# Attention: the hash bits of a pair of heads in one step of four column groups, and the place of its transposes

## The diff under test

For pairs 1 to 7 the bits come from one step of four matmuls, 32 columns of weights each, in the four column groups of 32 partitions: q and k, times the two halves of the sequence. The matmuls of pair 0 stay as they were. The bits of a pair then take 128 partitions x 384 columns in place of 768 columns, GpSimd scales half as many columns, and eight transfers of 12 rows x 384 columns place them, in place of four of 32 rows x 768 columns. The rows that no transfer writes any more are zeroed at the start. From pair 2 on the three transposes of a preparing step stand between S of tile u+2 and T of tile u, and no longer after T of tile u.

```diff
-NPREP = 6
+def npieces(pair):
+    return 5 if pair else 6
+NB2 = 2 * NBITS
 EARLY = 2
...
-    todo = [("prep", 1, k) for k in range(4, NPREP)]
+    todo = [("prep", 1, 4)]
     for u in range(NU):
         if u % (2 * per) == EARLY and u // (2 * per) + 2 < NPAIR:
-            todo += [("prep", u // (2 * per) + 2, k) for k in range(NPREP)]
+            todo += [("prep", u // (2 * per) + 2, k) for k in range(npieces(2))]
         if u + 2 < NU:
             steps.append(("S", u + 2))
+        G, n = divmod(u, per)
+        if G < NGRP - 1 and n in (2, 4) and todo and todo[0][2] < 4:
+            steps.append(todo.pop(0))
         steps.append(("T", u))
...
-        elif todo and (todo[0][1] == 1 or (todo[0][2] >= 4) == n % 2):
+        elif todo and todo[0][2] == 4 and n % 2:
             steps.append(todo.pop(0))
...
-NPLACED0, NPLACED = 4, 16
+NPLACED0, NPLACED = 4, 20
...
-    kbits = sb("kbits", [P, S], F32R)
+    kbits = sb("kbits", [P, HALF], F32R)
...
-        sp.wait_ge(*misc[("prep", pair, 5)][2])
+        sp.wait_ge(*misc[("prep", pair, 4)][2])
         if pair == 1:
-            sp.wait_ge(s_ze, 2)
+            sp.wait_ge(s_ze, 4)
         for h in range(2):
-            sp.dma_start(qB[64:96, i, h, :].bitcast(F32), bits[32 * h:32 * h + 32, :].bitcast(F32)).then_inc(s_pl[i], 16)
+            for half in range(2):
+                at = 32 * half + NB2 * h
+                sp.dma_start(qB[64:64 + NB2, i, h, half * HALF:(half + 1) * HALF].bitcast(F32),
+                             bits[at:at + NB2, 0:HALF].bitcast(F32)).then_inc(s_pl[i], 16)
         sp.wait_ge(s_kb, pair)
         for h in range(2):
-            sp.dma_start(kB[64:96, i, h, :].bitcast(F32), kbits[64 + 32 * h:96 + 32 * h, :].bitcast(F32)).then_inc(s_pl[i], 16)
+            for half in range(2):
+                at = 64 + 32 * half + NB2 * h
+                sp.dma_start(kB[64:64 + NB2, i, h, half * HALF:(half + 1) * HALF].bitcast(F32),
+                             kbits[at:at + NB2, :].bitcast(F32)).then_inc(s_pl[i], 16)
...
+                elif pair:
+                    if pair == 1:
+                        pe.wait_ge(K["s_plane4"], K["n_plane"])
+                    for kk in range(4):
+                        pe.wait_ge(*misc[("prep", pair, kk)][2])
+                    for t in range(2):
+                        for hf in range(2):
+                            g = 32 * (2 * t + hf)
+                            ins = nc.tensor.matmul(ps[g:g + 32, 0:HALF], pblk[:, 64:96],
+                                                   raw[:, i, t, hf * HALF:(hf + 1) * HALF], start=True, stop=True)
                 else:
-                    if pair == 0 and k == 4:
+                    if k == 4:
                         pe.wait_ge(K["s_plane"], K["n_plane"])
                     for t in range(2):
                         pe.wait_ge(*misc[("prep", pair, 2 * t + half)][2])
                     for t in range(2):
-                        ins = nc.tensor.matmul(ps[64 * t:64 * t + 64, 0:HALF], pblk[:, :],
+                        ins = nc.tensor.matmul(ps[64 * t:64 * t + 64, 0:HALF], pblk[:, 0:64],
                                                raw[:, i, t, half * HALF:(half + 1) * HALF],
                                                start=True, stop=True)
...
-                    pe.wait_ge(s_ze, 2)
+                    pe.wait_ge(s_ze, 4)
...
-                    nc.vector.tensor_scalar(bits[:, cols], bank(st)[:, 0:HALF], 0.0, cst[:, C_BIT:C_BIT + 1],
+                    at = C_BIT4 if pair else C_BIT
+                    nc.vector.tensor_scalar(bits[:, cols], bank(st)[:, 0:HALF], 0.0, cst[:, at:at + 1],
                                             ALU.is_gt, ALU.subtract).then_inc(s_md, 1)
...
-        for n, t in enumerate((qB, kB)):
-            nc.gpsimd.memset(t[96:128, :, :, :].bitcast(F32), 0.0).then_inc(s_ze, 1)
+        for n, t in enumerate((qB[96:128, 0], kB[96:128, 0], qB[64:128, 1], kB[64:128, 1])):
+            nc.gpsimd.memset(t.bitcast(F32), 0.0).then_inc(s_ze, 1)
             gp.wait_ge(s_ze, n + 1)
         for pair in range(NPAIR):
             split(gp, pair)
             if pair == 0:
                 continue
-            gp.wait_ge(*misc[("prep", pair, 5)][2])
-            nc.gpsimd.tensor_scalar(kbits[:, :], bits[:, :].bitcast(F32), MISS, None, ALU.mult
+            gp.wait_ge(*misc[("prep", pair, 4)][2])
+            nc.gpsimd.tensor_scalar(kbits[:, :], bits[:, 0:HALF].bitcast(F32), MISS, None, ALU.mult
...
-            for hh in range(2):
-                for n in (0, NBITS):
-                    act.dma_start(K["pblk"][64 * hh:64 * hh + 64, 32 * hh + n:32 * hh + n + NBITS], io["proj"]
-                                  ).then_inc(K["s_plane"], 16)
+            for first, apart, loaded in ((0, 32, K["s_plane"]), (64, NB2, K["s_plane4"])):
+                for hh in range(2):
+                    at = first + apart * hh
+                    act.dma_start(K["pblk"][64 * hh:64 * hh + 64, at:at + NB2].rearrange("p (c n) -> p c n", c=2),
+                                  io["proj"].unsqueeze(1).to_broadcast([D, 2, NBITS])).then_inc(loaded, 16)
...
+        for h in range(2):
+            at = 32 * g + NB2 * h + (NBITS if g < 2 else 0)
+            c[at:at + NBITS, C_BIT4] = 1.0
```

More of the change, by code:

```diff
@@ L31 @@
 MATCHED = -float(2 ** 34)
-C_ID, C_BIT, C_TIE, C_UP, C_ST = 0, 128, 130, 138, 266
+C_ID, C_BIT, C_BIT4, C_TIE, C_UP, C_ST = 0, 128, 129, 130, 138, 266
 C_FIRST = C_UP
@@ L65, in plan @@
     per = 2 * GU
-    todo = [("prep", 1, k) for k in range(4, NPREP)]
+    todo = [("prep", 1, 4)]
     for u in range(NU):
         if u % (2 * per) == EARLY and u // (2 * per) + 2 < NPAIR:
-            todo += [("prep", u // (2 * per) + 2, k) for k in range(NPREP)]
+            todo += [("prep", u // (2 * per) + 2, k) for k in range(npieces(2))]
         if u + 2 < NU:
             steps.append(("S", u + 2))
+        G, n = divmod(u, per)
+        if G < NGRP - 1 and n in (2, 4) and todo and todo[0][2] < 4:
+            steps.append(todo.pop(0))
         steps.append(("T", u))
-        G, n = divmod(u, per)
         if G == NGRP - 1:
@@ L1775, in program @@
         K["s_c0"] = s_c0 = sem("const_zeroed")
-        K["pblk"] = sb("pblk", [P, 64], F32)
+        K["pblk"] = sb("pblk", [P, 96], F32)
         K["onesb"] = sb("onesb", [P, P], BF16)
@@ L1791, in program @@
         K["s_const"], K["s_rest"] = s_const, sem("other_consts_loaded")
-        K["s_plane"], K["n_plane"] = sem("planes_loaded"), 16 * 4
+        K["s_plane"], K["n_plane"], K["s_plane4"] = sem("planes_loaded"), 16 * 2, sem("other_planes_loaded")
         K["s_gatew"], K["n_gatew"] = sem("gate_weights_loaded"), 16 * (4 + 8)
```

## What the kernel has to compute

```python
q_bits = (np.einsum('bhsd,dk->bhsk', q, proj) > 0).astype(np.int64)
k_bits = (np.einsum('bhsd,dk->bhsk', k, proj) > 0).astype(np.int64)
powers = 2 ** np.arange(n_bits)
mask = np.sum(q_bits * powers, axis=-1)[:, :, :, None] == np.sum(k_bits * powers, axis=-1)[:, :, None, :]
scores = np.where(mask, scale * np.matmul(q, k.transpose(0, 1, 3, 2)), -1000000000.0)
attn = np.exp(scores - np.max(scores, axis=-1, keepdims=True))
attn = attn / (np.sum(attn, axis=-1, keepdims=True) + 1e-09)
return np.matmul(attn, v).astype(np.float32)
```

## The kernel as it stood

| | before |
|---|---|
| time, median of 3 (lowest to highest) | 666.3 us (665.94 to 667.8) |
| profiled execution: its own time, its span | 669.37 us, 667.6 us |
| granted TensorE clock, mean | 0.986 |
| TensorE (PE) busy | 638.4 us, 96% |
| VectorE (DVE) busy | 361.9 us, 54% |
| ScalarE (ACT) busy | 292.0 us, 44% |
| GpSimd (POOL) busy | 153.4 us, 23% |
| chain of waits that ended last: PE, DVE, DMA | 86%, 5%, 3% |

### Its profile

One profiled execution on the slowest core, in us unless ns is written; L12 is line 12 of the kernel. 1 busy time (PEld: TensorE's weight loads), 2 busy tenths in 40 slices (PEclk: granted clock), 3 DMA queues, 4 the chain that ended last, 5 costly groups with the idle time before them and its releaser, 6 DMA issues.

```text
span 667.6 us, 11473 instructions
## 1 busy us (share of the span) xinstructions
PE 638.4 (96%) x4400; PEld 501.5 (75%) x4400; DVE 361.9 (54%) x1117; ACT 292.0 (44%) x549; POOL 153.4 (23%) x149
## 2 busy tenths in 40 slices
PE   7999999999999999798999999999959889999996
PEld 4777677677777665387898898989959857767774
DVE  6877767677777768778786867863302220000000
ACT  5867676766776767233352534431111101111110
POOL 5440303132225704101010110102321123322110
PEclk9999999999999999989999999999969989999999
DMA  8975645455563100635372544538973669999940
GB/s 205 232 170 127 160 119 125 118 120 143 160 174 86 32 2 11 236 126 170 109 266 93 194 151 150 181 121 270 375 250 93 225 204 339 355 339 343 354 149 17
DMA packets 73757, 118.45 MB, mean 177 GB/s; under 512 B 33400, under 2 KB 36600, under 8 KB 73426
## 3 DMA queue, kind: packets, MB, share of 16 engines
q1 hardware_dynamic: 69298, 108.72, 53.4%
q0 software_dynamic: 4080, 8.93, 3.8%
q10 hardware_dynamic: 320, 0.01, 0.0%
HBM read 88.13 MB, written 12.36 MB: 151 GB/s over the span
## 4 chain that ended last, share of the span: by engine, by line
PE 86%; DVE 5%; DMA 3%; issue 2%; another core or an unknown queue 2%; ACT 1%; POOL 1%; SPq 0%; POOLq 0%; DVEq 0%
PE psB L1020 13%; PE psB L1034 11%; PE psB L320 9%; PE psB L305 9%; PE psB L1693 9%; PE psB L1679 9%; PE psA L290 6%; PE psA L292 5%; PE psB L1058 2%; PE psB L335 2%; PE psA L956 2%; PE psB L267 2%; PE psB L259 1%; DMA xg<-x_scratch,recs 1%
## 5 line engine op out<-in xcount | busy, mean ns | idle before, releaser
L440 DVE TENSOR_REDUCE mx<-psA 128x1 f32<-128x768 f32 x96 | 91.8, 957 | 45.7 <-PE psA L292 44.1
L508 ACT ACTIVATE prob<-psA,ebi,esc 128x768 f32<-128x768 f32 x96 | 95.8, 998 | 28.8 <-DVE ebi L386 28.8
L1020 PE MATMUL psB<-xgT,w 128*128 128x192 f32 x512 | 94.3, 338 | 0.3 <-ACT xgT L1103 0.3
L1020 PEld LDWEIGHTS psB<-xgT,w 128*128 128x128 f32 x512 | 86.1, 197 | 6.0 <-issue 5.6
L1034 PE MATMUL psB<-hT,w 128*128 128x192 f32 x512 | 88.2, 329 | 0.0
L1034 PEld LDWEIGHTS psB<-hT,w 128*128 128x128 f32 x512 | 82.7, 190 | 0.3
L305 PE MATMUL psB<-cst,prob 128*128 128x128 f32 x576 | 78.7, 273 | 0.3
L290 PE MATMUL psA<-kH,qT 128*128 128x384 f32 x192 | 74.3, 387 | 2.8 <-ACT kB L547 1.6
L559 ACT COPY pT<-psB 128x512 f32<-128x512 f32 x96 | 56.5, 589 | 40.5 <-PE psB L305 39.5
L305 PEld LDWEIGHTS psB<-cst,prob 128*128 128x128 f32 x576 | 67.6, 140 | 6.0 <-DVE pT L453 1.9
L1740 DVE SCALAR_TENSOR_TENSOR ob<-psB,recs,xg 128x512 f32<-128x512 f32 x9 | 6.8, 751 | 117.2 <-PE psB L1693 117.2
(11 more groups left out here) (263 smaller groups left out, 886.8 us busy)
## 6 DMA issues: line engine op xcount, KB each, us to landing
w<-in_moe_w SPq DMA_DIRECT2D x34, 2048.0 KB
kH<-hi SPq DMA_DIRECT2D x30, 192.0 KB, 3.5
q_in<-in_q SPq DMA_DIRECT2D x16, 192.0 KB, 3.7
k_in<-in_k SPq DMA_DIRECT2D x16, 192.0 KB, 4.1
v_in<-in_v SPq DMA_DIRECT2D x8, 384.0 KB, 3.4
x_scratch<-x_of_batch SPq DMA_DIRECT2D x2, 1536.0 KB, 7.0
x_scratch<-x SPq DMA_DIRECT2D x8, 384.0 KB, 8.3
qT<-hi SPq DMA_DIRECT2D x15, 192.0 KB, 3.5
```

What stands on the lines that cost most here:

```text
L440: nc.vector.tensor_reduce(mx[:, u:u + 1], psS[u % 2][:, :, 0:HALF], AX.XY, ALU.max).then_inc(s_dv, 1)
L508: nc.scalar.activation(prob[:, u % 2, :, :], psS[u % 2][:, :, 0:HALF], ACT.Exp, bias=ebi[:, u:u + 1], scale=esc[:, u:u + 1], accum_out=den ...
L1020: ins = nc.tensor.matmul(ps[:, (f % 2) * CAP:(f % 2 + 1) * CAP], w1[:, k % 2, d, f * P:(f + 1) * P], xgT[:, k % 2, d, :], start=d == 0, st ...
```

## Expected

TensorE was taken to bound the attention stage, with 86% of the chain of waits. From 666.3 us, 4.5 us of removed bits steps went and 0.3 us of weight loads came back: 662.1 us, range 660.5 to 664.3.

## On the chip

Run time stayed within half a per cent, down by 0.35%.

| | before | after |
|---|---|---|
| time, median of 20 (lowest to highest) | 667.16 us (664.18 to 669.57) | 664.85 us (660.9 to 667.75) |
| ratio, 95% interval | | 0.9965 (0.9948 to 0.9982) |
| profiled execution: its own time, its span | 669.37 us, 667.6 us | 664.97 us, 663.2 us |
| granted TensorE clock, mean | 0.986 | 0.991 |
| TensorE (PE) busy | 638.4 us, 96% | 634.8 us, 96% |

The change made the kernel faster by 2.3 us, 0.35% (by the interval 1.2 to 3.5 us), about half of the 4.2 us that were forecast. The single runs of one kernel differ by more than that, and they do so with the clock: the fastest run after had a mean granted clock of 0.994, the slowest 0.986.

What follows compares the result with a forecast made beforehand.

Steps and rivals of the forecast that it cites:

- The main cause of the outcome: Attention stage: TensorE bounds it, so its time falls by the bits steps that leave its queue, 4.5 us.
- Four float32 matmuls in four column groups run side by side: Bits step, pairs 1 to 7: four overlap within 0.64 us; if singly, 2.56 us and 675.3 us, slower at chance 0.05.
- Every one of seven pairs gains: Attention, pairs 1 to 7: each loses one bits step of 0.64 us, 4.5 us in all.
- What the step costs: Bits step that stays: twice as many weight loads may give back some 0.05 us each, 0.3 us in all.
- More placements and other loads cost nothing: Additional small placements and memsets: they lie far ahead of their users and cost nothing.
- The moved transposes are neutral: Attention: TensorE's work is unchanged, ScalarE's 0.47 us copy to raw moves into a 0.93 us gap; counted as nothing.

## Review

### Why the gain was half of the forecast

The forecast: TensorE sets the pace of the attention, each of seven pairs loses one step of bits of 0.64 us, 4.5 us in all, 0.3 us comes back for more weight loads, and 662.1 us remain. Measured were 664.85 us (660.9 to 667.75), 2.3 us less than before. Tiles are counted through the attention from 0 to 95, twelve to a pair of heads.

Of the 2.75 us between forecast and measured time, 0.86 us is the time before: the forecast started from a median of three runs, 666.3 us, and the median of twenty is 667.16. The other 1.9 us is gain that did not come.

**The main cause of the outcome, right.** For pairs 3 to 7 two steps of bits of 0.64 us each became one of 0.78 us on an engine that doesn't wait. Between the scores of tile 25 and tile 80 the attention took 139.99 us before and 137.25 us after, 2.74 us less for five pairs. With the transposed pieces moved alone the same stretch took 139.96 us and the kernel 667.1 us beside 667.3. The attention ended 2.12 us earlier in the two traces, and the medians of the kernel differ by 2.3 us (1.2 to 3.5 by the interval).

**Four float32 matmuls in four column groups run side by side: right.** The step takes 0.78 us, and four matmuls one after the other would take 2.56 us. A second set of four behind the first added 0.64 us, just what two matmuls in two groups cost.

**Every one of seven pairs gains: the step that failed.** The forecast read the price of a step from one stretch in the middle of the attention, where TensorE doesn't wait, and multiplied by seven. That gives 0.6 us a pair after what it gave back. The five later pairs gave 0.55 us each, and pairs 1 and 2 with the start, for which 1.2 us were forecast, took 0.54 us more.

Pair 1's removed step stood ahead of the scores of tile 3, which wait for a transfer that places the second head's operands. With the projection weights loaded as before, TensorE idled 0.66 us there. With two unused matmuls put back in that place, tile 3 followed tile 2 after 2.36 us, and without them after 2.26 to 2.43 us in three kernels. So 0.64 us of the 4.5 had never been on the path. The row of that tile in the trace before shows no wait, since the step of bits filled it.

**What the step costs, mis-sized.** The forecast gave back 0.05 us a step for twice the weight loads. The traces show 0.14 us in the later pairs, for another reason. Two 64-column matmuls had followed a 64-column value product without a break, with weights loaded 0.32 us after the last ones. Behind that product TensorE's loads pause for 0.60 us in front of the 32-column matmuls, as they do in front of 128-column ones. With the four matmuls done twice the cost came once and not twice (1.42 us for eight against 0.78 for four). And where the step stands between 128-column transposes and 128-column scores, as pair 1's does, both kinds of step change the width twice, and they cost the same: 1.54 us from transposes to scores with two matmuls of 64 columns, 1.53 us with four of 32. So it hangs on the change of width, and not on the number of loads or groups. The Trainium skill states it in "TensorEngine Tiling (Array Packing)", Key Properties: a change of the tiling mode, though not of the tile, drains TensorE. The traces agree: 0.14 us for the additional change of width behind a value product, and nothing where there is none. Over six pairs that is 0.84 us in place of the forecast 0.3 for seven.

**More placements and other loads cost nothing: wrong.** Eight short transfers take 6.2 us to issue in the one queue for pair 1, where four longer ones took 2.6 us, and the gate weights stand behind them. The last two of these were issued from 41.94 us on in the changed kernel, and from 36.25 us on before, and the first turning back of a product, which wants them, was late: tile 15 followed tile 14 after 2.45 us, and 2.11 us before. With a wait for a quarter of the gate weights it took 2.12 us; but in two other kernels it took 2.10 and 2.12 us unmended, so this is a price of 0 to 0.5 us by the run. The forecast gave no term to the new way of loading the projection weights. With it the first scores began 0.2 to 0.5 us later in three traces, against three with the old loads, and 1.31 us later in the changed kernel's own than in the kernel before.

**The moved transposes are neutral: right in the sum, not in each tile.** The new rule for their slots skips one tile of pair 2, and a piece went from a stretch where three transposes were hidden to one where they are not (1.38 us to 1.70 us at tile 13). With the piece put back one step earlier, 0.23 us of the 0.32 returned at the next tile. The first piece of pair 2 now stands in front of tile 5's own transposes and waited 0.24 and 0.35 us for its load in two kernels. In the later pairs, on the other hand, the bits account for 2.50 of the 2.74 us (five times 0.50, that is 1.28 less 0.78); nearly all of the other 0.24 us came at four tiles that took 0.05 to 0.08 us less each, and the kernel with the transposes moved alone shows the same gain there.

Summed by stretch, the 2.1 us that the changed kernel's trace misses of the 4.2 are 1.0 us up to the scores of tile 3 (0.6 forecast, 0.42 us later instead), 0.7 us from there to tile 25 (0.6 forecast, 0.12 us more instead), 0.3 us in the five later pairs, where the change of width took 0.7 us in place of 0.2 and 0.24 us came back, and 0.1 us behind them. How much of the first two comes in an average execution stays open: the scores of tile 3 were 0.42 us late in the changed kernel, and 0.08 to 0.51 us in the others with the new step, and the scores of tile 95 began 2.12 us earlier in the changed kernel's trace, and 2.4 to 2.7 us earlier in three kernels that differ from it only near the start.

### What to carry to other kernels

Read the price of a small TensorE step from what the rows around it do, not from its matmuls: next to work of the same width it cost its columns here, and at another width a change of mode more. Count the changes of width with the step and without it. When a step is removed many times, look at each place once, above all in the start-up, where it may be filling a wait that shows only when it is gone. And count the transfers that a change adds in a queue that issues in order: what is late is what stands behind them.

### What the runs showed of the hardware

- Four float32 matmuls of 32 columns of weights, 384 columns each, cost 0.64 us more in a row of their own kind, the same as two of 64 columns. Put between 64-column and 128-column work they cost 0.14 us more than the two of 64 columns; between 128-column work on both sides they cost the same (1.53 and 1.54 us from neighbour to neighbour).
- At the start, six transposes took 1.51 us in one trace, 1.26 us in another, and 0.84 to 0.89 us in five, though the profile lists a granted clock of 1.00 for the first 12 us of the changed kernel (1.51 us) and of the kernel before (0.84 us). The ten warm-up matmuls ahead took 4.45 us in the first two and 3.74 us in the kernel before; but also 4.45 us in one of the five. The Trainium skill, "TensorE: Matmul & The Clock Gate", What's actually happening, states that the array starts at 1.2 GHz and goes to 2.4 GHz once it has been busy, at a point that varies from run to run. The lengths and their variation between executions agree with that, though the listed clock of 1.00 does not show it.
- A stretch of the same 110 or so matmuls took 15.30 us at a granted clock of 0.89 and 13.60 us at 1.00, in two executions that did the same work there.
